# Placing two groups of small attention products beside others in a fused delta-rule attention and MLP kernel

### What does this kernel compute?

```python
def _attn_ref(q, k, v, beta):                      # B, H, S, D = 4, 8, 768, 48
    k_n = k / (np.linalg.norm(k, axis=-1, keepdims=True) + 1e-06)
    for t in range(S):
        y[:, :, t] = np.einsum('bhd,bhde->bhe', q[:, :, t], state)
        v_old = np.einsum('bhde,bhd->bhe', state, k_n[:, :, t])
        state = state + beta[:, :, t, None, None] * np.einsum('bhd,bhe->bhde', k_n[:, :, t], v[:, :, t] - v_old)

x = attn_out.transpose(0, 2, 1, 3).reshape(B * S, H * D)     # 3072 x 384
h = x @ w_in;  x = (maximum(h, 0) + log1p(exp(-abs(h)))) @ w_out     # 384 -> 2048 -> 384
h = x @ w2_in; out = (h * cos(h)) @ w2_out
```

### Which lines change?

Two groups of jobs get other places, on all engines, and `CONTENT` follows. The scores of step 0 (`scores(c, 0)`, P0), for chunks 2 to 5, move from place 4 to place 6, in front of the Gram products of the next chunk's step 1 (S1); their eviction `take_p` moves to place 6 as well, and the bank that their first half borrows is that of two places later. The next chunk's keys on state (`keys_on_state(c + 1, 0)`, KS0) move from place 28 to place 26, directly behind the read-out of step 1 (Y1), with their eviction `take_rest`; they borrow no bank any more, and the transposes YT1 stay at place 27.

```diff
--- before.py
+++ after.py
@@ -53,14 +53,13 @@
 FIRST = ("Q0", "P0", "K1", "T1", "Q1", "P1", "X1", "T0", ("M1", 0), ("M1", 1), ("F1", 0), "V0", ("F1", 1), "KS1",
          "V1", "YT0")
 ORDER_1 = ("Q0", "KS0", "P0", "T1", "S1", "T0", "M1", "F1", "V0", "SN0", "S0", "KS1", "Y0", "V1", "Q1", "SN1", "P1",
-           "YT0", "Y1", "YT1", "KS0")
-ORDER = ("Q0", "P0", "T1", "S1", "T0", "M1", "F1", "S0", "V0", "SN0", "KS1", "Y0", "V1", "Q1", "SN1", "P1", "YT0", "Y1", "YT1",
-         "KS0")
+           "YT0", "Y1", "KS0", "YT1")
+ORDER = ("Q0", "T1", "P0", "S1", "T0", "M1", "F1", "S0", "V0", "SN0", "KS1", "Y0", "V1", "Q1", "SN1", "P1", "YT0", "Y1", "KS0",
+         "YT1")
 
 
 LENT_1 = {"KS0": 4}
-LENT = {"P0": 4, "M1": 12, "V0": 16, "SN0": 18, "KS1": 20, "V1": 22, "SN1": 24, "Y1": 26}
-LENT_AHEAD = {"KS0": 28}
+LENT = {"P0": 6, "M1": 12, "V0": 16, "SN0": 18, "KS1": 20, "V1": 22, "SN1": 24, "Y1": 26}
 CONTENT = {}
 
 
@@ -93,8 +92,6 @@
                 lend(_c, _job, LENT[_job])
         elif _c + 1 < NCH:
             place_contents(_c + 1, _job)
-            if _job in LENT_AHEAD:
-                LENDER[CONTENT[_c + 1, _job, 0]] = (_c - 1) * FT + LENT_AHEAD[_job] // 2
 SLOTS = [n % 4 for n in range(BASE)]
 for _n in range(BASE, len(CONTENT)):
     SLOTS.append(4 if _n in LENDER else sum(_m not in LENDER for _m in range(BASE, _n)) % 3)
@@ -1260,10 +1257,10 @@
             yield
             take_x(1, 0, "YT0")
             yield
+            take_rest(2, 0, "KS0")
             yield
             take_x(1, 1, "YT1")
             yield
-            take_rest(2, 0, "KS0")
             yield
             yield
             reduce(3)
@@ -1280,9 +1277,9 @@
             if after:
                 scale_keys(c + 1)
             yield
+            yield
+            yield
             take_p(c, "P0")
-            yield
-            yield
             if after:
                 take_s(c + 1, 1, "S1")
             yield
@@ -1327,11 +1324,11 @@
             yield
             take_x(c, 0, "YT0")
             yield
-            yield
-            take_x(c, 1, "YT1")
-            yield
             if after:
                 take_rest(c + 1, 0, "KS0")
+            yield
+            take_x(c, 1, "YT1")
+            yield
             yield
             yield
             if c + 2 < NCH:
@@ -1742,10 +1739,10 @@
             turn_out(1, "YT0", "Y0")
             yield
             read_out(1, 1, "Y1")
+            keys_on_state(2, 0, "KS0")
             yield
             turn_out(1, "YT1", "Y1")
             yield
-            keys_on_state(2, 0, "KS0")
             yield
             yield
             yield
@@ -1759,11 +1756,11 @@
             yield
             yield
             yield
-            scores(c, 0)
             yield
             if after:
                 keys_transposed(c + 1, 1)
             yield
+            scores(c, 0)
             if after:
                 gram(c + 1, 1)
             yield
@@ -1803,11 +1800,11 @@
             turn_out(c, "YT0", "Y0")
             yield
             read_out(c, 1, "Y1")
-            yield
-            turn_out(c, "YT1", "Y1")
-            yield
             if after:
                 keys_on_state(c + 1, 0, "KS0")
+            yield
+            turn_out(c, "YT1", "Y1")
+            yield
             yield
             yield
             yield
```

More of the change, by code:

```diff
@@ L1282, in attention @@
             yield
-            take_p(c, "P0")
             yield
             yield
+            take_p(c, "P0")
             if after:
@@ L1329, in attention @@
             yield
+            if after:
+                take_rest(c + 1, 0, "KS0")
             yield
@@ L1332, in attention @@
             yield
-            if after:
-                take_rest(c + 1, 0, "KS0")
             yield
@@ L1805, in attention @@
             read_out(c, 1, "Y1")
+            if after:
+                keys_on_state(c + 1, 0, "KS0")
             yield
@@ L1808, in attention @@
             yield
-            if after:
-                keys_on_state(c + 1, 0, "KS0")
             yield
```

### What does the profiler show before the change?

The page is one execution under the profiler, slowest core; times in us unless marked ns, Lnnn a source line. Parts: engine busy times, 40 slices in busy tenths (PEclk is TensorE's granted clock), DMA queues, the critical chain, the costliest instruction groups (busy, mean ns, idle before and its releaser), DMA issues.

```text
span 994.6 us, 23444 instructions
## 1 busy us (share of the span) xinstructions
PE 953.7 (96%) x9960; PEld 794.5 (80%) x9960; DVE 734.0 (74%) x1132; ACT 517.8 (52%) x854; POOL 333.1 (33%) x417
## 2 busy tenths in 40 slices
PE   3579999999999999999999999999999999999998
PEld 3578878888888888888788888888888888888897
DVE  5977886778687777856746668768778778687775
ACT  5664744563655456444645545545555455554543
POOL 2089748804940791296002793100101001001000
PEclk9669999999999999999999999999999999999999
DMA  9314113102200310111006311000102001010011
GB/s 213 64 36 95 33 51 66 49 17 46 64 9 19 66 49 2 24 29 48 17 4 222 96 32 64 1 1 24 41 1 65 1 11 54 0 31 3 1 33 32
DMA packets 110679, 42.50 MB, mean 43 GB/s; under 512 B 89040, under 2 KB 105936, under 8 KB 110576
## 3 DMA queue, kind: packets, MB, share of 16 engines
q1 hardware_dynamic: 105984, 39.73, 16.1%
q10 hardware_dynamic: 4592, 1.28, 0.7%
HBM read 31.56 MB, written 9.44 MB: 41 GB/s over the span
## 4 chain that ended last, share of the span: by engine, by line
PE 80%; DVE 10%; POOL 5%; issue 2%; ACT 1%; DMA 1%; ACTq 0%; DVEq 0%; POOLq 0%
PE quad L1865 15%; PE bank L1843 8%; PE bank L1844 8%; PE bank L1845 8%; PE quad L1872 8%; PE bank L1865 7%; PE quad L1843 4%; PE quad L1845 4%; PE quad L1844 4%; PE bank L1872 3%; POOL inv L566 3%; DVE blk L1037 2%; POOL blk L563 2%; PE quad L1863 1%; DVE inv L1138 1%
## 5 line engine op out<-in xcount | busy, mean ns | idle before, releaser
L1364 DVE TENSOR_TENSOR g_lo<-tmp,g_hi 128x512 fp32r<-128x512 f32 x192 | 155.4, 810 | 6.6
L1843 PE MATMUL bank<-x_hi,wi_hi 128*128 128x512 f32 x372 | 146.6, 394 | 1.3 <-issue 1.3
L1844 PE MATMUL bank<-x_lo,wi_hi 128*128 128x512 f32 x372 | 145.0, 390 | 0.0
L1845 PE MATMUL bank<-x_hi,wi_lo 128*128 128x512 f32 x372 | 145.0, 390 | 0.0
L1865 PE MATMUL quad<-g_hi,wo_hi 128*128 128x512 f32 x368 | 143.6, 390 | 0.0
L1865 PE MATMUL quad<-g_hi,wo_lo 128*128 128x512 f32 x368 | 143.4, 390 | 0.0
L566 POOL TENSOR_TENSOR inv<-inv,blk 128x31 f32<-128x31 f32 (+15 forms) x155 | 120.2, 776 | 12.1
L1872 PE MATMUL quad<-g_lo,wo_hi 128*128 128x512 f32 x368 | 117.3, 389 | 0.0
L603 POOL TENSOR_TENSOR x_lo<-x_raw,x_hi 128x1536 fp32r<-128x1536 f32 x6 | 23.2, 3859 | 269.2 <-ACT x_hi L635 269.2
L1362 DVE CAST g_hi<-tmp 128x512 fp32r<-128x512 f32 x192 | 98.0, 511 | 20.2 <-PE quad L1872 0.5
L929 ACT ACTIVATE tmp<-bank,consts 128x512 f32<-128x512 f32 x72 | 49.7, 690 | 119.0 <-PE bank L1845 119.0
(11 more groups left out here) (220 smaller groups left out, 1940.5 us busy)
## 6 DMA issues: line engine op xcount, KB each, us to landing
stage<-in_moe_w_in SPq DMA_DIRECT2D x32, 192.0 KB, 3.2
stage<-in_moe_w_out SPq DMA_DIRECT2D x8, 768.0 KB, 5.1
qn<-in_q SPq DMA_DIRECT2D x24, 192.0 KB
x_t<-x_res SPq DMA_DIRECT2D x6, 768.0 KB, 3.4
x_raw<-x_t SPq DMA_DIRECT2D x6, 768.0 KB, 5.0
res_v<-in_v SPq DMA_DIRECT2D x22, 192.0 KB, 3.7
out_x<-res SPq DMA_DIRECT2D x160, 24.0 KB, 1.5
kn<-in_k SPq DMA_DIRECT2D x32, 96.0 KB, 3.1
```

The lines of the kernel that those rows point to most:

```text
L1364: nc.vector.tensor_tensor(lo, g, hi.bitcast(FP32), ALU.subtract).then_inc(g_ready, 1)
L1843: mm(dst, wi_hi[:, ft, kt, :], hi[:, kt, :], start=(kt == 0), stop=False)
L1844: mm(dst, wi_hi[:, ft, kt, :], lo[:, kt, :], start=False, stop=False)
L1845: last = mm(dst, wi_lo[:, ft, kt, :], hi[:, kt, :], start=False, stop=(kt == KT - 1))
```

### How long did it take before?

| | |
|---|---|
| median of 3 runs | 997.2 us (996.81 to 998.08) |
| profiled execution's span | 994.6 us |
| TensorE busy | 953.7 us (96%), 9960 matmul records |
| VectorE busy | 734.0 us (74%) |
| ScalarE busy | 517.8 us (52%) |
| GpSimd busy | 333.1 us (33%) |
| chain that ended last | TensorE 80%, VectorE 10%, GpSimd 5% |

### What did the forecast say?

The prediction took TensorE to bound the stretch where attention and products interleave. Merges -2.1 us and key-transpose waits +1.8 us summed to -0.3 us, giving 996.9 us, range 994.9 to 998.8.

### Faster or slower?

New time over old: 1.0024, so close to no change.

The changed kernel took 999.92 us (median of 8, 997.58 to 1001.59), the kernel before 997.11 us (median of 8, 996.63 to 998.27). The ratio of the two, kernel after over kernel before, is 1.0024, with a 95% interval of 1.0015 to 1.0033: slower by about 2.4 us (the medians differ by 2.8 us). The profiled execution spans 998.5 us against 994.6 us. In the changed kernel all lines from 95 on stand three lower: keys on state are L1501, the key transposes L1408, `product1` L1840 to L1842, `product2` L1862 and L1869, the scaling of the keys L1105.

The account below looks back on a forecast made before the run.

Parts of the forecast that it names:

- the side that was given the least chance: Whole kernel: slower than the kernel before by over 0.2%, chance 0.11.
- its terms sum to +0.9 us: Scores of step 0, chunks 2 to 4: three merges save 0.9 us, waits of the key transposes cost 1.8 us.
- TensorE bounds the stretch, and the work is the same: Where attention and products interleave, TensorE is busy 104.78 of 105 us at full clock; the change removes no product.
- Merging two groups saves 0.3 us each: Small groups merged on TensorE: turning from large to small matmuls and back is paid once, 0.3 us saved per merge.
- the 0.33 us: Step 0's keys on state: part of the place's cost spent turning from large to small matmuls and back, 0.33 us.
- The sum of 2.1 us: Four merges of keys on state and three of scores with Gram products, 7 x 0.3 = 2.1 us saved.
- The key transposes will wait, 1.8 us over three chunks: Key transposes come 1.28 us sooner, before VectorE's scaling ends: new wait up to 0.9 us, 1.8 us over three chunks.
- Four merges of keys on state are pure gain, 1.2 us: Keys on state, chunks 1 to 4: four merges at 0.3 us each, with no cost set against them.
- The evictions behind the bigger groups end in time, and the new PSUM places cost nothing: Behind bigger groups: evictions end before the next product needs them; new PSUM places wait for buffers long free; no cost.
- the place gave up 1.28 us: A small group standing alone between large products costs 1.28 us; without the scores there, TensorE reaches key transposes that much sooner.

### Why was the prediction wrong?

The prediction put the time at 996.9 us, within 0.2% of before, with 998.8 us as the upper end. The kernel took 999.92 us, 2.4 us more than before by the ratio, outside of the range and on the side that was given the least chance. The main causes are two: the transposes of the next chunk's keys now wait for VectorE's scaling, and a long group of small matmuls at the end of chunk 1 outruns the fetch of TensorE's instructions. With both repaired, by splitting VectorE's scaling in two and by putting chunk 1's keys on state back behind the transposes, the changed kernel's ratio to the kernel before fell from 1.0024 to 0.9991 (0.9980 to 1.0001); the split alone gives the kernel before 0.9989.

Each half of the change was also run alone. For the keys on state the prediction's term is -1.2 us, and the runs gave +0.4 us (ratio 1.0004). For the scores its terms sum to +0.9 us, and the runs gave +1.6 us (1.0016). So of the 2.7 us between forecast and time, some 1.6 us lie in the keys' term and 0.7 us in the scores', each known to about 1 us.

- **TensorE bounds the stretch, and the work is the same.** Right. It made 9960 matmul records before and after, and was busy 952.5 us against 953.7 us. The steps by which the changed kernel's trace falls behind are TensorE standing still or running at half clock.

- **Merging two groups saves 0.3 us each.** Right as a size. At the ends of chunks 3 and 4 the changed kernel gains 0.37 us each on the kernel before. At the end of chunk 2 it loses 0.40 us: a break of 0.25 us stands in `product2` behind the group, and a later `product2` starts 0.46 us further behind, as VectorE rounded its operand late, after a reduction of 1.74 us. For the scores the 0.33 us shows once the key transposes don't wait: the kernel with the changed order and the split scaling gains 0.33, 0.34 and 0.32 us in chunks 2, 3 and 4 (with both repairs 0.31 and 0.33 us in chunks 3 and 4, but a loss of 0.31 us in chunk 2). The sum of 2.1 us never appeared whole, because both kinds of merge brought a stand-still of their own.

- **The key transposes will wait, 1.8 us over three chunks.** The mechanism was right, and the term too small. With only the scores moved, the trace shows gaps of 1.14, 0.96 and 0.93 us ahead of the transposes where large matmuls are spaced 0.23 us: 2.3 us of waiting. The start of the next products slipped by 0.83, 0.49 and 0.46 us net, 1.8 us, with 1.0 us of merges already taken off: 2.8 us gross. By the times the scores' move alone cost a ratio of 1.0016 (1.0008 to 1.0025), where the prediction's own terms (-0.9 + 1.8 us) give 1.0009, the low end of that interval. It fell to 0.9993 (0.9985 to 1.0002) when the scaling was split so that the transposes need only its first half. In the changed kernel's own profile the waits were shorter, 0.36, 0.36 and 0.51 us beyond the spacing. The prediction had worked out 0.9 us from one chunk and then discounted the other two, on no row. The waits came in all three.

- **Four merges of keys on state are pure gain, 1.2 us.** This is the step that failed. With only the keys on state moved the kernel took 997.43 us against 997.40 us (0.9994 to 1.0014): no gain. Read-out and keys on state together are 192 matmuls with 192 weight loads, issued in 3.1 us, where a large product issues nine of each in about 2 us. At the end of chunk 1 TensorE stood still inside this group for 1.42 us, waiting for no semaphore. A 16 KB packet of the instruction queue had started at 161.90 us; work went on at 164.15 us, 2.25 us later. With the stream moved on by 128 records at its start and no other change, the break left chunk 1's group, breaks came up in the same groups of chunks 3 and 4, and the kernel took 998.53 us. In nine traces there are 28 such breaks of 0.35 us or more from 60 us on. In all of them work went on 2.17 to 2.90 us after the packet's start, and they stand only at places of TensorE's stream that are whole multiples of 256 records apart. The changed kernel's 20,217 records come to 255.9 for each of its 79 packets. So what TensorE lacks there is the next block of its instructions, not an operand or a bank. This part of the forecast had no term for a wait of that kind.

- **What the place alone doesn't decide.** The edge at record 4033, in a part of the stream that no edit but the added matmuls touched, broke in eight traces, where the packet had started 0 to 8 records ahead of it. It didn't break in the kernel with both repairs, where the packet had started 128 records and 3.0 us ahead. The edge at record 6593 broke for 0.89 us in the kernel before with the split (packet 151 records ahead) and not in the kernel before without it (255 records and 3.4 us ahead). In no trace did an edge break, from 60 us on, where the packet had started over 3.0 us before TensorE came to it. What makes a packet start late isn't shown. A long dense group leaves less time: its 384 records take 3.1 us, so 256 of them take 2.1 us, an estimate by proportion, and from packet to work it took at least 2.17 us in the 28 breaks.

- **The size of a block.** Breaks stand at multiples of 256 records from each other, and the 79 packets carry 1.29 MB. The Trainium skill, in "Runtime: NRT & Kernel Launch", section "Instruction fetch mechanics", says that an engine's instructions are refilled in blocks of 16 KiB, 256 instructions, by a DMA queue of the sequencer's own, and that crossing a block is mostly hidden. The traces agree on the size. They agree on "mostly" too: the changed kernel's trace has breaks at five edges from 60 us on (0.98, 1.13, 1.42, 0.86 and 0.25 us) beside 79 packets in all, and they stand in or right behind dense runs of small matmuls.

- **After the break, the clock.** In the profiled run of the changed kernel the stand-still was followed, 1.0 us after work went on, by 3.4 us at a granted clock of 0.50, 1.2 GHz. The stretch from `product2` to the next large product took 4.33 us against 2.76 us before: 1.6 us on top of the break. The same stand-still in the kernel with only the keys moved was followed by full clock. Of the 14 breaks of over 1.1 us from 80 us on in all traces, two were followed by the half clock, this one and one of 1.95 us with only the scores moved. The changed kernel's times spread wider than those of the kernel before, 997.58 to 1001.59 us against 996.63 to 998.27 us; that the clock is the reason isn't shown, as how often it falls in the timed runs was not measured.

- **The evictions behind the bigger groups end in time, and the new PSUM places cost nothing.** Nearly right: the list of waits from 80 to 535 us has 1.7 us for VectorE's rounded operand against 1.3 us before. No wait in the traces is put down to a new bank place.

- **What stays open.** With chunk 1's keys on state alone put back, the changed kernel was at 1.0011 (1.0002 to 1.0019); with the scaling alone split, at 1.0012 (0.9999 to 1.0024). Both intervals overlap that of the changed kernel, so the loss isn't divided sharply between the two causes; only the scores' share is separated by its interval. The split also gave the kernel before 0.6 us (0.9989), for which no wait of the keys accounts. Against that control the change with the split alone still costs 1.0023, and with both repairs 1.0002: the loss is gone, but of the merges that are left, some 1.8 us by the prediction's 0.3 us each, nothing shows in the time; each of these ratios is known to about 0.001. The changed kernel's trace has one more gap of 0.86 us, in chunk 2's solved values. It is a block's edge as well (record 6593). It occurred too in a kernel with neither group moved, and the scores' move with the split was at 0.9993 in spite of it, so it isn't the main cause.

### What carries over to other kernels?

Before an item is taken out from between two others, look up when the input of the one behind it is ready: here 0.4 us of slack was all that the key transposes had, and the place gave up 1.28 us. Price it in every chunk, from its own rows. A group of small matmuls is also a burst of instructions; if a merge makes a run of several hundred, look in the trace for pauses that name no semaphore, count the records between them (here whole multiples of 256), and shift the stream by some instructions to see whether they move. A gain of 0.3 us a merge is soon eaten by one break of 1.4 us.

### What did the hardware show that was not expected?

- Small float32 matmuls ran TensorE dry of instructions: breaks of 1.42, 1.42 and 1.16 us at the same matmul in three kernels, ending 2.25 to 2.72 us after the 16 KB instruction packet started.
- All 28 such breaks in nine traces stand at edges of blocks of 256 records of TensorE's stream. Where the packet had started over 3.0 us before TensorE reached the edge, as in the kernel with both repairs at record 4033, there was none.
- A break of 1.42 us and one of 1.95 us were each followed by 3.4 us at half the granted clock, in the first case with large matmuls spaced 0.43 us in place of 0.23 us. Twelve others of over 1.1 us, one of them of 1.67 us, were not.
- Such breaks moved to other chunks when 128 records were put ahead of them, so the time of an unchanged order depends on what merely stands before it.
